# First up products of a fused attention and MLP kernel from unsplit fp32 operands

**Profiler page.** One profiled execution on the slowest core, in us unless ns is written; L12 is line 12 of the kernel. 1 busy time (PEld: TensorE's weight loads), 2 busy tenths in 40 slices (PEclk: granted clock), 3 DMA queues, 4 the chain that ended last, 5 costly groups with the idle time before them and its releaser, 6 DMA issues.

```text
span 616.0 us, 12255 instructions
## 1 busy us (share of the span) xinstructions
PE 570.7 (93%) x4610; PEld 518.3 (84%) x4610; DVE 430.2 (70%) x865; ACT 370.3 (60%) x813; POOL 210.8 (34%) x192
## 2 busy tenths in 40 slices
PE   3758898999999999999999999999999999997984
PEld 3647787999999999999899989999999999986362
DVE  7978798987778768877797869786887443444132
ACT  4645646575757576756666675748575867664021
POOL 3403353444333434433434342524334223222000
PEclk9979899999999999999999999999999999999897
DMA  8967234132313223231414141413100039968438
GB/s 321 332 204 241 82 104 126 59 117 65 104 46 118 73 70 95 68 115 39 143 40 142 40 142 40 142 39 126 57 15 7 4 126 401 397 234 295 128 111 276
DMA packets 47459, 81.35 MB, mean 132 GB/s; under 512 B 4256, under 2 KB 29984, under 8 KB 47392
## 3 DMA queue, kind: packets, MB, share of 16 engines
q1 hardware_dynamic: 47392, 80.48, 39.7%
HBM read 71.02 MB, written 4.72 MB: 123 GB/s over the span
## 4 chain that ended last, share of the span: by engine, by line
PE 80%; DVE 11%; ACT 4%; issue 2%; DMA 1%; SPq 1%; DVEq 0%; ACTq 0%
PE hb L1107 30%; PE yb L1122 29%; PE ab L986 3%; PE ab L974 3%; PE hb L1270 2%; PE ab L968 1%; PE ab L998 1%; PE yb L1242 1%; PE ab L943 1%; PE pb L1132 1%; DVE zs L1346 1%; DVE A L1406 1%; PE pb L1141 1%; PE pb L1153 1%; PE hb L1242 1%
## 5 line engine op out<-in xcount | busy, mean ns | idle before, releaser
L683 POOL TENSOR_TENSOR g_lo<-ang,g_hi 128x384 fp32r<-128x384 f32 x128 | 133.6, 1044 | 303.6 <-ACT g_hi L811 303.6
L1107 PE MATMUL hb<-x_hi,win 128*128 128x384 f32 x768 | 222.9, 345 | 13.7 <-DVE ang L1656 7.7
L1122 PE MATMUL yb<-wout,g_hi 128*128 128x384 f32 x768 | 196.6, 337 | 0.0
L1107 PEld LDWEIGHTS hb<-x_hi,win 128*128 128x128 f32 x768 | 142.1, 190 | 23.3 <-issue 8.6
L1122 PEld LDWEIGHTS yb<-wout,g_hi 128*128 128x128 f32 x768 | 139.0, 189 | 0.4 <-POOL g_lo L683 0.2
L1107 PE MATMUL hb<-x_lo,win 128*128 128x384 f32 x384 | 129.1, 336 | 0.0
L1122 PE MATMUL yb<-wout,g_lo 128*128 128x384 f32 x384 | 129.1, 336 | 0.0
L806 ACT ACTIVATE ang<-hb 128x384 int32<-128x384 f32 x128 | 62.4, 487 | 102.2 <-PE hb L1107 102.1
L1648 DVE SCALAR_TENSOR_TENSOR ang<-ang,hb 128x384 f32<-128x384 int32 x128 | 70.5, 551 | 66.5 <-ACT ang L806 65.7
L1656 DVE SCALAR_TENSOR_TENSOR ang<-ang,hb 128x384 f32<-128x384 f32 x128 | 70.0, 547 | 63.3 <-ACT ang L819 62.8
L817 ACT ACTIVATE ang<-ang 128x384 f32<-128x384 f32 x128 | 67.2, 525 | 50.4 <-DVE ang L1648 50.2
(11 more groups left out here) (244 smaller groups left out, 671.5 us busy)
## 6 DMA issues: line engine op xcount, KB each, us to landing
over_att<-w_dram SPq DMA_DIRECT2D x8, 1536.0 KB, 12.8
zs<-zs_dram SPq DMA_DIRECT2D x16, 384.0 KB, 3.4
zp<-zp_dram SPq DMA_DIRECT2D x16, 384.0 KB, 4.0
kT<-k_by_channel_dram SPq DMA_DIRECT2D x16, 384.0 KB, 5.0
rT<-r_by_channel_dram SPq DMA_DIRECT2D x16, 384.0 KB, 6.4
over_win<-w_dram SPq DMA_DIRECT2D x4, 1536.0 KB, 13.3
over_wout<-w_dram SPq DMA_DIRECT2D x4, 1536.0 KB, 7.8
v_tok<-v_by_token_dram SPq DMA_DIRECT2D x16, 288.0 KB, 3.2
```

The source lines that it names most:

```text
L683: g.tensor_tensor(g_lo[(T * NF + f) % RING][:, :], ang[f % 2][:, :], g_hi[(T * NF + f) % RING][:, :].bitcast(F32), ALU.subtract).then_inc( ...
L1107: last = t.matmul(hb[f % 2][:, 0:TT], win[:, f, w, k, :], x[:, k, :], start=(n == 0), stop=(n == 3 * DK - 1))
L1122: last = t.matmul(yb[c][:, 0:DM], gx[(T * NF + f) % RING][:, c * P:(c + 1) * P], wout[:, f, w, :], start=(f == 0 and n == 0), stop=(f == N ...
```

**Starting point.**

- median of 3 runs: 618.71 us (616.61 to 618.94)
- the profiled execution, own time: 617.73 us
- its span in the profile: 616.0 us
- PE (TensorE matmul) busy: 570.7 us, 93% of the span
- DVE (VectorE) busy: 430.2 us, 70%
- ACT (ScalarE) busy: 370.3 us, 60%
- POOL (GpSimd) busy: 210.8 us, 34%
- mean granted clock of TensorE: 0.978 of full speed

**Computes.**

```python
state = np.zeros((B, H, D, D))              # B, H, S, D = 4, 8, 768, 48
for t in range(S):
    cur = np.einsum('bhd,bhe->bhde', u[None] * kt, vt)
    y[:, :, t] = np.einsum('bhd,bhde->bhe', rt, state + cur)
    state = wt[:, :, :, None] * state + np.einsum('bhd,bhe->bhde', kt, vt)

h = x @ w_in                                # 3072x384 @ 384x2048
g = h * np.cos(h)
x = g @ w_out                               # 2048 -> 384

logits = x @ phi                            # 32 slots, 4 for each of 8 experts
slot_input = softmax_over_tokens(logits).T @ x
slot_out = relu(slot_input @ w1) @ w2       # each expert on its own slots
return softmax_over_slots(logits) @ slot_out
```

**Patch.** The first four up products of the first tile take the raw fp32 weights and the raw fp32 x instead of the three fp32r matmuls, so they need neither split. VectorE no longer makes two low parts ahead of the slots: it makes the decays, scale, prefix and reading of the next tile's first quad there, and x_lo in slot 0. The low parts are all made in the slots, that of w_in's first quarter last, in slot 14, for the second tile. The fourth high part moves from ahead of the slots into slot 1 on ScalarE, the loads of w_out come after those of w_in of the same quarter in a new order, and the two quads of the second tile get other slots.

```diff
--- before.py
+++ after.py
@@ -64,17 +64,18 @@
 QUAD_STEPS = 13
 
 
-SECOND_SLOTS = [[-2, -2, -1, -1, 0, 1, 2, 3, 4, 5, 6, 6, 7], [2, 5, 3, 4, 7, 8, 9, 10, 10, 11, 12, 12, 13]]
+SECOND_SLOTS = [[-3, -3, -2, -2, -1, 0, 1, 2, 3, 4, 5, 5, 6], [3, 4, 4, 5, 6, 7, 8, 10, 10, 11, 12, 12, 13]]
 
 
 NSTAGE = 4
 
 
 WEIGHT_ORDER = [n + half * NSTAGE for n in range(NSTAGE) for half in range(2)]
-ACT_PARTS = {1: [4], 3: [5], 5: [6], 7: [7]}
-DVE_FIRST, DVE_PARTS = [0, 1], {0: [2], 1: [3], 6: [4], 7: [6], 8: [5], 13: [7]}
+ACT_PARTS = {1: [3], 3: [4], 5: [5], 7: [6], 9: [7]}
+RAW_UP = NF // NSTAGE
+DVE_PARTS = {1: [1], 2: [2], 6: [3], 7: [4], 8: [5], 11: [6], 13: [7], 14: [0]}
 FOLD_SLOT = 12
-LOW_BY_DVE = DVE_FIRST + [n for slot in sorted(DVE_PARTS) for n in DVE_PARTS[slot]]
+LOW_BY_DVE = [n for slot in sorted(DVE_PARTS) for n in DVE_PARTS[slot]]
 
 
 USES = ["kt0", "kt1", "a01h0", "a01h1", "a2h0", "a2h1", "yp0", "yp1"]
@@ -535,11 +536,14 @@
                 sp.dma_start(FIRST_RTOK[q][:, :, :, :], rtok_d[0, q]).then_inc(first_rk_in[q], 16)
                 sp.dma_start(FIRST_KTOK[q][:, :, :, :], ktok_d[0, q]).then_inc(first_rk_in[q], 16)
 
-            def load_weights(stage):
+            def load_win(stage):
                 n = NF // NSTAGE
                 for f in range(stage * n, (stage + 1) * n):
                     sp.dma_start(win_raw[:, f, LO, :, :],
                                  win_d[:, f * P:(f + 1) * P].rearrange("(k p) n -> p k n", p=P)).then_inc(w_in[stage], 16)
+
+            def load_wout(stage):
+                n = NF // NSTAGE
                 fs = slice(stage * n, (stage + 1) * n)
                 sp.dma_start(wout_raw[:, fs, LO, :],
                              wout_d.rearrange("(f p) n -> p f n", p=P)[:, fs, :]).then_inc(w_in[NSTAGE + stage], 16)
@@ -567,17 +571,21 @@
                 load_first(q)
             for q in range(QUADS):
                 load_first_tokens(q)
-            load_weights(0)
-            load_weights(1)
+            load_win(0)
+            load_wout(0)
+            load_win(1)
             load_quad(1, 0)
             move_first_y(0)
             move_first_y(1)
             load_products(1, 0)
             load_tokens(1, 0)
-            load_weights(2)
+            load_wout(1)
+            load_win(2)
             load_quad(1, 1)
             load_tokens(1, 1)
-            load_weights(3)
+            load_wout(2)
+            load_win(3)
+            load_wout(3)
             sp.dma_start(phi[:, :, :], phi_d.rearrange("(k p) n -> p k n", p=P)).then_inc(phi_in, 16)
             for T in range(1, NT - 1):
                 for q in range(QUADS):
@@ -786,7 +794,6 @@
                 first_y(0)
                 first_states(1)
                 high_of_weights(2)
-                high_of_weights(3)
                 first_y(1)
 
             def x_out(T, slot):
@@ -874,10 +881,10 @@
                 a.copy(cT[:, 4:EARLY_CT, :], ab[1][:, 0:(EARLY_CT - 4) * P].rearrange("p (m n) -> p m n", n=P)).then_inc(ct_read, 1)
 
             first_tile()
-            x_out(0, X_OUT_SLOT)
             for slot in range(FIRST_SLOT, 0):
                 for T, q, step in quads_at(0, slot):
                     attention(T, q, step)
+            x_out(0, X_OUT_SLOT)
             for T in range(NT):
                 tile_steps(T, T - 1 if T else None)
 
@@ -1088,20 +1095,36 @@
 
                 pe.wait_ge(w_lo, LOW_BY_DVE.index(n) + 1)
 
+            def raw_up(f):
+
+                if f == 0:
+                    pe.wait_ge(w_in[0], 16 * (NF // NSTAGE))
+                    for q in range(QUADS):
+                        pe.wait_ge(x_in[q], XQ)
+                wait(pe, g_done, 0, NF, f - 1)
+                for k in range(DK):
+                    last = t.matmul(hb[f % 2][:, 0:TT], win_raw[:, f, LO, k, :], x_raw[:, k, :], start=(k == 0), stop=(k == DK - 1))
+                last.then_inc(h_full, 1)
+
             def mlp(T, slot):
                 if slot < NF:
                     f = slot
-                    if f == 0:
+                    if T == 0 and f < RAW_UP:
+                        raw_up(f)
+                        return
+                    if f == (0 if T else RAW_UP):
 
                         wait(pe, x_lo_done, T, DK, 1)
 
                     if T == 0 and f % (NF // NSTAGE) == 0:
                         low_part(2 * f // (NF // NSTAGE))
+                    if T == 1 and f == 0:
+                        low_part(0)
 
                     wait(pe, g_done, T, NF, f - 1)
                     n = 0
                     for k in range(DK):
-                        if f == 0 and k:
+                        if f == (0 if T else RAW_UP) and k:
                             wait(pe, x_lo_done, T, DK, k + 1)
                         for w, x in ((HI, x_hi), (HI, x_lo), (LO, x_hi)):
                             last = t.matmul(hb[f % 2][:, 0:TT], win[:, f, w, k, :], x[:, k, :],
@@ -1571,22 +1594,22 @@
                     diagonal_sum(0, q, FIRST_RTOK[q])
                     diagonal_blocks(0, q, FIRST_A[q]).then_inc(spread, 1)
                     first_settle(q)
-                for n in DVE_FIRST:
-                    low_of_weights(n)
 
             def second_quad():
 
                 decays(1, 0)
-                scale(1, 0, seed)
-                x_low(0, X_OUT_SLOT)
                 products_of_last(dve, 1, 0)
                 wait(dve, kr_in[0], 0, 32, 32)
                 v.tensor_tensor(k_end[:, :], kT[0][:, :], zs[0][:, :], ALU.mult).then_inc(k_end_done, 1)
+                scale(1, 0, seed)
                 prefix(1, 0, seed)
+                reading(1, 0)
 
             def low_of_weights(n):
                 i = WEIGHT_ORDER[n]
                 dve.wait_ge(w_hi, n + 1)
+                if n == 0:
+                    dve.wait_ge(h_full, RAW_UP)
                 v.tensor_tensor(weights_part(i, LO), weights_part(i, LO, True),
                                 weights_part(i, HI).bitcast(F32), ALU.subtract).then_inc(w_lo, 1)
 
@@ -1713,6 +1736,8 @@
                     if mid == 0:
                         for n in DVE_PARTS.get(slot, []):
                             low_of_weights(n)
+                        if slot == 0:
+                            x_low(0, X_OUT_SLOT)
                         if slot == FOLD_SLOT:
                             make_fold()
                     if mid == NT - 1 and slot == DIVIDE_SLOT:
```

**Predicted.** The first tile was taken as paced by VectorE and ScalarE until about 100 us, then TensorE busy without a break. 4 us recovered less 2.3 added gave about 2 won: 616.8 us expected, between 612.5 and 621.0.

**Effect.** Slower: a run takes 1.8% more time than it did.

With the change the kernel takes 629.34 us (median of 4 runs, 626.89 to 630.30) against 618.24 us before: a ratio of 1.0182, 95% interval 1.0153 to 1.0212, 11.1 us slower. The profiled execution of after took 626.89 us, the fastest of its four, with a span of 625.1 us against 616.0.

What follows compares the result with a forecast made beforehand.

Steps and rivals of the forecast that it cites:

- 4.1 us more: VectorE in the slots: 0.95 us of reading leaves, x_lo (1.50) and two low parts (1.76 each) come in.
- the 2.3 us of it that come before TensorE is full: Added VectorE work in the first tile's slots, expected to meet idle time; subtracted as 2.3 us.
- VectorE's idle time: Gaps in the first tile expected to meet the added work, such as 3.0 us in 70 to 80 us.
- 4 us of recovery: First tile: making the next quad a slot earlier takes away part of the stalls, 3 to 4 us.
- The strongest way to the other side, 622.8 us: Slots: VectorE finds no idle time for the 4.1 us, so every slot slips; slower overall had chance 0.13.
- The head of the tile: First up product starts about 1.2 us sooner, ends about when it did, a few tenths either way.
- The prices of the forecast: First up product as three fp32 matmuls of 384 columns: about 2.3 us, near 4.5 at the lower clock.
- From there on every microsecond reaches the end almost whole: From about 100 us TensorE is busy without a break, so earlier wins or losses reach the end almost whole.
- The low part of w_in's first quarter falls where TensorE is full and should cost nothing: VectorE's 1.76 us low part comes where TensorE is already full, so it should cost nothing.
- The recovery of 3 to 4 us: First tile: the next quad, made a slot earlier, takes away 3 to 4 us of stalls.

**Why the prediction was wrong.**

**The main cause: VectorE makes the low parts of the weights too late for TensorE, which runs about two slots ahead of it.** The worst is the low part of w_in's last quarter in slot 11, used by block 12: TensorE stood 7.18 us before it, where it had stood 1.39 us in the kernel before, then ran its next products at a lower clock. With that part alone moved from slot 11 to slot 9 the changed kernel took 622.42 instead of 629.34 us; with it alone moved from slot 7 to slot 11 the kernel before took 623.71 instead of 617.16 us. With all low parts ahead of their use the changed kernel took 618.59 us, 1.0016 (0.9999 to 1.0032) of the kernel before. So the placing is nearly the whole of the 11.1 us, and this one part the larger share.

**The step that failed.** The forecast counted what VectorE does in the slots (x_lo and two low parts in, the reading out, 4.1 us more), took the 2.3 us of it that come before TensorE is full as the price, to be met by VectorE's idle time, and set 4 us of recovery against them. That sum says how much work there is, not when somebody needs it. The list of slots in the diff told when: the part for block 12 stood in slot 11, that for block 8 in slot 7, w_in's second quarter for block 4 in slot 2. In before the part for block 12 stood in slot 7. Setting each part's slot against its first use, less the two slots that TensorE runs ahead, would have shown the stall without any run. The sum could not show it: in 90 to 100 us of the kernel after VectorE was busy 9.61 of 10 us, TensorE 3.73, and it was the order of VectorE's work that was wrong.

**The strongest way to the other side, 622.8 us, had the wrong mechanism.** It had VectorE's 4.1 us make every slot slip. With that work left in and only placed earlier, the kernel took 618.59 us. In the kernel after the largest slip sits where a low part is awaited: of the lag at the angles of VectorE, 6.65 us arose between slots 11 and 13.

**The head of the tile was better than forecast, in part by luck.** The forecast had the first product start 1.2 us sooner and end when it did before, since fp32 matmuls at the lower clock would take 4.5 us. The start came 1.11 us nearer to x's landing (1.24 us between landing and product before, 0.13 after), as forecast. The product took 2.89 us, less than the 3.26 of the nine passes before, for TensorE's granted clock was higher. Windows over the first product alone, kernel before and kernel after (length; busy us of TensorE's matmuls, its weight loads, VectorE, ScalarE and GpSimd; granted clock, DMA share, GB/s):

```profile
38.87:42.13 3.26, 3.26 (x11) 3.16 (x12) 3.26 (x4) 0.18 (x1) 0.00 (x0) 0.50 1.01 300
36.81:39.70 2.89, 2.89 (x8) 1.26 (x8) 0.00 (x0) 1.27 (x3) 0.00 (x0) 0.73 0.92 287
```

That clock was not the change's doing alone: with the same head and only low parts moved, the same product took 3.69 us (granted clock 0.59) in one kernel and 3.26 us (0.65) in another. The prices of the forecast were sound: at the full clock two fp32 products took 4.19 us together, 2.1 us each, close to the 2.3 forecast, and one that ran at a granted clock of 0.50, in the kernel with early low parts, took 4.21 us, close to the 4.5. The lead of 2.43 us at the first angle is the 1.11 us of the start, 0.37 us of the shorter product and 0.95 us from x landing sooner, for which the forecast had no term; in the three kernels with the new head x landed at 36.68 to 37.02 us, in the two with the old at 37.63 and 37.82, and why was not tried.

**"From there on every microsecond reaches the end almost whole", from about 100 us on, held**: the kernel after was 8.12 us late at the first angle of tile 1 and 8.11 at the last of tile 7. The span shows 9.1 us and the medians 11.1; the profiled execution was the fastest of the four.

**"The low part of w_in's first quarter falls where TensorE is full and should cost nothing" did not hold.** It stands in slot 14, and the angle of slot 15 went from 7.2 us late to 8.9; one slot later it was 8.1, and there it stayed. So TensorE's full queue took back some 0.8 of 1.7 us. TensorE's own timeline shows the rest: its up products were 7.20 us late at block 15 of the first tile and 8.04 at block 0 of the second, before which it waited for x_lo, made on VectorE behind that low part:

```profile
122.85 0.45 PE L1130 MATMUL hb<-x_hi,win 128*128 128x384 f32 x1 [0.68 <-DVE x_lo L1664]
```

**The recovery of 3 to 4 us did not last.** The forecast had it from the next quad, made a slot earlier. In the kernel with early low parts the lead was 1.7 us at the angle of slot 0 and 4.1 at slot 8, but down to 1.4 by tile 1, and the times cannot be told from those of before. Of the 2.7 us that went, 1.1 went between the angles of slots 9 and 10, where VectorE now makes the low part of w_in's last quarter, and 0.9 between slot 14 and tile 1, around the low part of w_in's first quarter. How much of that is VectorE's work and how much the clock was not tried.

**What the wait costs beyond itself.** After 7.18 us without work TensorE's clock was at the lower of its two levels (1.2 GHz; granted 0.50 from 100.9 to 104.1 us): nine passes took 3.25 us, and 1.80 at the next up product (2.4 GHz; granted 1.00 from 109.0 to 110.9 us). The chain of waits of the kernel after, start us, us, what:

```profile
99.20 1.66 DVE win L1613
100.86 0.04 issue
100.91 3.25 PE hb L1130 x9
104.16 2.65 PE yb L1145 x9
106.81 0.80 PE ab L975 x24
107.61 1.45 PE ab L981 x24
109.06 1.80 PE hb L1130 x9
```

That is 1.45 us more for the up product, and 1.1 for the nine passes after it (2.65 against 1.56 at the full clock). TensorE began block 11 0.12 us later than before and block 13 7.20 us later. The step of 7.1 us is the wait of 7.18, less the waits of 1.39 and 1.19 us that stood there before, and these 2.5 us of clock. The Trainium skill ("TensorE: Matmul & The Clock Gate", Part 1) says that the throttled state is the default and that activity releases it; this trace agrees, with 3.25 us after the wait and 1.80 a few products later.

**What to carry to other kernels.**

When preparation is moved from ahead of a loop into it, write for each piece the slot in which it is made beside the slot of its first use, and take off the slots by which the consumer runs ahead (here two, from the two buffers of h). The sum of work against idle time decides nothing as long as one piece comes late: in the kernel before, the same low part on VectorE, moved from slot 7 to slot 11, cost 6.6 us. Where the trace puts a wait down to "issue", look whether another engine ended something a tenth of a microsecond before.

**What the runs showed of the hardware.**

Three fp32 matmuls of 384 columns took 2.1 us at the full clock, and nine fp32r passes of the same product 1.56 to 1.80 us: an unsplit fp32 product costs TensorE only some 0.3 to 0.5 us more than the three-part product whose split it spares. At the lower clock it was 4.21 against 3.26 us.

The same instruction on VectorE, a low part of 128x1536, took 1.74 us at 99 us, but 2.53 at 53 us and 2.81 at 72 us. The timeline of GpSimd in the kernel after, beside the low parts at 53.00, 71.92 and 85.25 us, suggests why:

```profile
52.79 1.13 POOL L691 TENSOR_TENSOR g_lo<-ang,g_hi 128x384 fp32r<-128x384 f32 x1 [1.91 <-ACT g_hi L818]
...
71.70 1.41 POOL L658 TENSOR_TENSOR r_tok<-r_tok,k_tok 128x576 f32<-128x576 f32 x1 [0.99 <-DVE r_end L1426]
...
85.35 2.51 POOL L691 TENSOR_TENSOR g_lo<-ang,g_hi 128x384 fp32r<-128x384 f32 x1 [2.10 <-ACT g_hi L818]
```

In the five profiles 40 low parts were made. The ten that took 2.5 us or more each began 0.2 us after a TENSOR_TENSOR of GpSimd had begun; the other 30 took 1.73 to 1.77 us, and none of them had more than 0.2 us of an earlier GpSimd instruction left. Where the low part came first, GpSimd's instruction was the long one: 2.51 us at 85.35, against a median of 1.0 for all of its line. So it looks as if the one that starts second stands until the first is done; no kernel was run to separate the two.
